# A second home for r, k, w of odd units through the second chunk, and low parts of weights computed by GpSimd

### What does this kernel compute?

```python
for t in range(S):                                   # attention, per batch and head
    cur = einsum('bhd,bhe->bhde', u[None] * kt, vt)
    y[:, :, t] = einsum('bhd,bhde->bhe', rt, state + cur)
    state = wt[:, :, :, None] * state + einsum('bhd,bhe->bhde', kt, vt)
x = y.transpose(0, 2, 1, 3).reshape(3072, 384)
x = (sigmoid(x @ w_gate) * (x @ w_val)) @ w_out      # 384 -> 1536 -> 384
h = maximum(x @ w_in, 0.0)
return (h * h) @ w_out2                              # 384 -> 2048 -> 384
```

### Which lines change?

Odd units of the first two chunks use a second buffer, now placed over x2_out, which is first written when the second chunk ends. The fetch of a unit there waits for the unit two before it, and no longer for the one directly before. The product rk0 of units 5 to 8 has a wait of its own for the sums of the unit before. The 27 low parts of the second chunk are subtracted by GpSimd behind its constants, in the same order and with the same semaphore; VectorE's calls for them are gone.

```diff
@@ -110,15 +110,14 @@
         x_hi = common.put("x_hi", [P, KC, TOK], F32R)
         x_lo = common.put("x_lo", [P, KC, TOK], F32R)
 
-        early = Region(x_at)
-        rkw_early = [early.put(f"{name}_early", [P, 2, J, D]) for name in ("rt", "kt", "wt")]
-
         rd_early = Region(common.at - 4 * TOK).put("rd_early", [HD, B, C])
-        assert early.at <= common.at - 4 * KC * TOK
         g_full = common.put("g_full", [P, 2, TOK])
         g_hi = common.put("g_hi", [P, 2, TOK], F32R)
         g_lo = common.put("g_lo", [P, 2, TOK], F32R)
+        other = Region(common.at)
+        rkw_other = [other.put(f"{name}_other", [P, 2, J, D]) for name in ("rt", "kt", "wt")]
         x2_out = common.put("x2_out", [P, KC, TOK])
+        assert other.at <= common.at
 
         w1 = Region(common.at)
         w1_hi, w1_lo, w1_raw, w1_at = [], [], [], []
@@ -168,7 +167,7 @@
 
         def rkw_of(n):
 
-            return rkw_early if in_first_chunk(n) and n % 2 == 1 else (rt, kt, wt)
+            return rkw_other if isinstance(n, int) and n < 2 * G and n % 2 == 1 else (rt, kt, wt)
 
         def rd_of(n):
             return rd_early if in_first_chunk(n) and n % 2 == 1 else rd_usual
@@ -474,8 +473,9 @@
                 c1, g1 = c + (g + 1) // G, (g + 1) % G
                 c2, g2 = c + (g + 2) // G, (g + 2) % G
                 if not (last and g + 2 >= G):
-                    wait_for(blk.sem, blk_all(n + 1))
-                    wait_for(edge_ready, n + 2)
+                    user = n if isinstance(n, int) and n + 2 <= 2 * G else n + 1
+                    wait_for(blk.sem, blk_all(user))
+                    wait_for(edge_ready, user + 1)
                     load_rkw(c2, g2)
                 if not (last and g + 1 >= G):
                     wait_for(ysm.sem, ysm.after(n, 7))
@@ -484,9 +484,8 @@
                     load_vn(c1, g1)
 
             def early_window(n):
-                used = n if n + 2 <= G else n + 1
-                sp.wait_ge(blk.sem, blk_all(used))
-                sp.wait_ge(edge_ready, used + 1)
+                sp.wait_ge(blk.sem, blk_all(n))
+                sp.wait_ge(edge_ready, n + 1)
                 load_rkw((n + 2) // G, (n + 2) % G)
                 sp.wait_ge(ysm.sem, ysm.after(n, 7))
                 load_vt((n + 1) // G, (n + 1) % G)
@@ -591,6 +590,12 @@
                                                      pattern=[[-2 * h * sign, 16 // h], [0, h]],
                                                      channel_multiplier=sign))
             assert done[0] == CONST_DONE
+
+            pool.wait_ge(wlo_ready, PARTS * THIRDS)
+            for i in range(PARTS * THIRDS, FIRST_SPLITS):
+                pool.wait_ge(whi_ready, i + 1)
+                raw, hi, lo = third_of(i)
+                nc.gpsimd.tensor_tensor(lo, raw, hi.bitcast(F32), ALU.subtract).then_inc(wlo_ready, 1)
 
 
 
@@ -1237,6 +1242,8 @@
                     if name == "rk0":
 
                         at_least(dve, sup.sem, sup.after(n - (2 if blk_order(n) is EARLY_ORDER else 3), 3))
+                        if isinstance(n, int) and G < n <= 2 * G:
+                            dve.wait_ge(blk.sem, blk_after(n - 1, "sums"))
                         tt(pairs[:, :, 0:4, :], r_[:, :, :, :], k_[:, :, :, :], MUL).then_inc(blk.sem, 1)
                     elif name == "rw":
                         tt(rw[:, :, :, :], r_[:, :, 2:4, :], w_[:, :, 1:3, :], MUL).then_inc(blk.sem, 1)
@@ -1479,13 +1486,11 @@
                 raw, hi, lo = third_of(i)
                 split_lo(lo, raw, hi, wlo_ready)
 
-            def chunk(c, m, first=False, last=False):
+            def chunk(c, m, last=False):
                 for g in range(G):
                     for slot in range(SLOTS):
                         feed(m, FPU * g + slot // 3, slot % 3)
                         attention(c, m, g, slot, last)
-                        if first and split_in_chunk(g * SLOTS + slot) is not None:
-                            weights_lo(split_in_chunk(g * SLOTS + slot))
                 split_tile(c)
 
             nc.vector.memset(att[:, :, :, :], 0.0).then_inc(clear_ready, 1)
@@ -1495,7 +1500,7 @@
             dve.wait_ge(const_ready, CONST_DONE)
             dve.wait_ge(clear_ready, 4)
             first_chunk()
-            chunk(1, 0, first=True)
+            chunk(1, 0)
             with dve.Fori(2, NC - 1) as c:
                 chunk(c, c - 1)
             chunk(NC - 1, NC - 2, last=True)
```

### Where does the old version spend its time?

The page is one execution under the profiler, slowest core; times in us unless marked ns, Lnnn a source line. Parts: engine busy times, 40 slices in busy tenths (PEclk is TensorE's granted clock), DMA queues, the critical chain, the costliest instruction groups (busy, mean ns, idle before and its releaser), DMA issues.

```text
span 1086.3 us, 25957 instructions
## 1 busy us (share of the span) xinstructions
PE 1037.5 (96%) x10296; PEld 892.2 (82%) x10296; DVE 660.1 (61%) x1711; ACT 512.1 (47%) x1133; POOL 6.2 (1%) x34
## 2 busy tenths in 40 slices
PE   4887999999999999999999999999999999999995
PEld 3776778888878887888888888999999999999995
DVE  6897997887788878887875444333333434333332
ACT  4874665655655656556555434233332333333321
POOL 2000000000000000000000000000000000000000
PEclk9899999999999999999999999999999999999998
DMA  4532111211211121112110520002001020100100
GB/s 157 181 111 62 40 38 42 65 41 39 66 41 38 38 68 38 40 47 65 47 35 2 212 80 29 30 1 59 1 18 42 1 59 1 34 25 0 29 0 29
DMA packets 63586, 52.91 MB, mean 49 GB/s; under 512 B 27120, under 2 KB 55920, under 8 KB 63472
## 3 DMA queue, kind: packets, MB, share of 16 engines
q1 hardware_dynamic: 63472, 51.32, 15.6%
HBM read 41.88 MB, written 9.44 MB: 47 GB/s over the span
## 4 chain that ended last, share of the span: by engine, by line
PE 80%; DVE 8%; ACT 5%; issue 3%; DMA 2%; SPq 2%; DVEq 0%; ACTq 0%
PE psum L784 24%; PE psum L786 23%; PE psum L785 23%; ACT rz L967 3%; PE psum L616 2%; SPq L442 2%; PE psum L608 1%; PE psum L692 1%; DVE rd L1303 1%; DMA wt<-in_w 1%; PE psum L697 1%; PE psum L726 1%; PE psum L765 1%; DVE w_lo L1458 1%; DVE g_lo L1458 1%
## 5 line engine op out<-in xcount | busy, mean ns | idle before, releaser
L942 ACT CAST g_hi<-g_full 128x512 fp32r<-128x512 f32 x168 | 104.3, 621 | 219.4 <-DVE g_full L1470 142.6
L784 PE MATMUL psum<-x_hi,w_hi 128*128 128x512 f32 x432 | 177.7, 411 | 6.6 <-DVE g_full L1470 4.3
L1523 DVE SCALAR_TENSOR_TENSOR g_full<-psum,g_full 128x512 f32<-128x512 f32 x96 | 66.5, 693 | 184.4 <-ACT g_full L1188 184.4
L786 PE MATMUL psum<-x_hi,w_lo 128*128 128x512 f32 x432 | 170.1, 394 | 0.0
L785 PE MATMUL psum<-x_lo,w_hi 128*128 128x512 f32 x432 | 169.5, 392 | 0.0
L1458 DVE TENSOR_TENSOR g_lo<-g_full,g_hi 128x512 fp32r<-128x512 f32 x168 | 115.8, 689 | 85.9 <-ACT g_hi L942 85.9
L1188 ACT ACTIVATE g_full<-psum 128x512 f32<-128x512 f32 x96 | 57.5, 599 | 194.4 <-PE psum L786 194.4
L784 PE MATMUL psum<-w_hi,g_hi 128*128 128x384 f32 x384 | 129.4, 337 | 0.7 <-DVE g_lo L1458 0.7
L786 PE MATMUL psum<-w_hi,g_lo 128*128 128x384 f32 x384 | 129.5, 337 | 0.0
L785 PE MATMUL psum<-w_lo,g_hi 128*128 128x384 f32 x384 | 129.0, 336 | 0.0
L967 ACT ACTIVATE rz<-rd,head_mask 96x256 f32<-96x256 f32 x220 | 99.9, 503 | 28.8 <-DVE rd L1303 28.6
(11 more groups left out here) (138 smaller groups left out, 1792.8 us busy)
## 6 DMA issues: line engine op xcount, KB each, us to landing
w_raw<-in_moe_w_out SPq DMA_DIRECT2D x7, 768.0 KB, 7.8
vt<-in_v SPq DMA_DIRECT2D x48, 96.0 KB
vn<-in_v SPq DMA_DIRECT2D x48, 96.0 KB, 4.1
x_scratch<-x_out SPq DMA_DIRECT2D x18, 256.0 KB, 2.5
x_in<-x_scratch SPq DMA_DIRECT2D x6, 768.0 KB, 4.3
out_y<-o_sb SPq DMA_DIRECT2D x24, 192.0 KB
rt<-in_r SPq DMA_DIRECT2D x44, 96.0 KB
kt<-in_k SPq DMA_DIRECT2D x44, 96.0 KB
```

What stands on the lines that cost most here:

```text
L784: mm(o, a_hi, b_hi, start=first, stop=False, skip_group_check=True)
L786: return mm(o, a_lo, b_hi, start=False, stop=last, skip_group_check=True)
L942: return nc.scalar.copy(hi, src).then_inc(ready, 1)
L1523: nc.vector.scalar_tensor_tensor(g_full[:, f % 2, :], psum[:, h_bank(f), :], 0.0, g_full[:, f % 2, :], op0=ALU.max, op1=MUL).then_inc(q_re ...
```

### What were the times without the change?

| | |
|---|---|
| time, median of 3 runs | 1088.38 us (1087.4 to 1088.8) |
| profiled execution, its own time | 1088.1 us |
| its span | 1086.3 us |
| TensorE busy | 1037.5 us (96%) |
| VectorE busy | 660.1 us (61%) |
| ScalarE busy | 512.1 us (47%) |
| GpSimd busy | 6.2 us (1%), 34 instructions |
| chain of waits from 76 to 100 us, by share | DMA wt<-in_w 25.1%, ScalarE rz 11.5%, SyncE's queue (L442) 11.2%, VectorE rd 7.5% |

### What happened to the run time?

About level: a run takes 0.32% more time than it did.

The kernel took 1092.0 us (median of 7 runs, 1090.8 to 1093.0) against 1088.4 us before: a ratio of 1.0032, with a 95% interval of 1.0020 to 1.0044. It is slower by 0.3%, clear of the noise. The profiled execution took 1091.4 us, with a span of 1089.4 us. One number given ahead is wrong: there are 27 thirds of the weights in all, 9 split in the first chunk and 18 in slots 5 to 22 of the second, so the trace shows 18 subtractions on GpSimd and not 27. At 0.684 us each, 12.3 us of instructions left VectorE: nine between the level products of units 4 and 5 and nine between those of units 5 and 6.

The account below looks back on a forecast made before the run. TensorE bounds the kernel nearly everywhere, but waits for a late VectorE in the second chunk. Gains of 5.5 us (loads) and 2 us (subtractions) sum to 7.5 us, from 1088.4 to about 1081 us, range 1075.5 to 1086.

Parts of the forecast that it names:

- The loads: Second chunk, unit 5: fetching r, k and w a unit sooner ends VectorE's wait and the clock's dip, 5 to 6.5 us.
- The subtractions: Second chunk: moving low-part subtractions to GpSimd relieves a nearly full VectorE; at most about 5.6 us, counted as 2 us.
- that 5%: Second chunk: each GpSimd subtraction holds VectorE's operand path for twice 0.68 us, giving 1092.6 us; chance 5%.
- the count of 27: Second chunk: 27 subtractions of 0.68 us, 18.5 us, leave VectorE.
- the third unit of the prediction's sum: Last of three second-chunk units said to hold the subtractions; it exceeds a later unit by 0.6 us.

### Why was the prediction wrong?

**The main cause.** Subtractions on GpSimd, whose operands lie in SBUF, held up VectorE instructions that also read two operands from SBUF and began while one of them ran. In the changed kernel 13 such instructions were longer by 1.0 to 1.1 us each, 13.7 us together, and two more by 0.3 us, against 12.3 us of subtractions taken from VectorE (18 of 0.684 us). With the loads changed alone (the second home and the earlier fetch, VectorE keeping its subtractions) the kernel took 1081.9 us, a gain of 6.8 us; with the subtractions moved alone it took 1097.5 us, a loss of 8.9 us; with both, 1092.0 us against 1088.4. Idle subtractions on GpSimd, whose result nobody reads and with VectorE's own kept, cost 10.3 us on top of the loads, and idle fills that read nothing cost 0.1 us.

The Trainium skill, SBUF — State Buffer, in the section on the two separate sides of SBUF, states that VectorE and GpSimd share a port pair under an exclusive lock, that a VectorE operation with two SBUF inputs takes it against a GpSimd operation that reads SBUF, and that the other then blocks for the whole instruction. The traces agree: all stretched instructions have two SBUF operands, the eight predicated copies with one operand in PSUM kept their 2.56 us, fills stretched nothing, and where VectorE came first it was GpSimd's subtraction that grew, to 2.14 us from 1.27.

**The loads: right, and a little too small.** The prediction said that the fetch of unit 5's r, k and w a unit earlier removes 5.4 us of VectorE's wait, 4.3 us of TensorE's and a dip of the granted clock, 5 to 6.5 us on the path. All three went, and the loads alone gained 6.8 us. A unit is two heads of a chunk of 128 steps, units 4 to 7 are the second chunk, and each unit begins on TensorE with its level products. Their start, read from the traces, shows where the gain arises (us):

| | unit 4 | unit 5 | unit 6 | unit 7 | unit 8 |
|---|---|---|---|---|---|
| before | 98.0 | 125.1 | 152.4 | 177.3 | 205.9 |
| loads alone | 92.2 | 119.2 | 146.5 | 171.5 | 199.5 |
| both (the change) | 92.5 | 122.1 | 152.3 | 178.4 | 206.4 |
| loads and idle subtractions | 92.2 | 122.9 | 154.6 | 180.8 | 208.7 |

With the loads alone the lead is 5.8 us at unit 4 and 6.4 at unit 8, and 6.6 us at the end of the profiled executions (6.8 between the medians). Half a microsecond of it is there at unit 3 already (63.3 against 63.9 us), behind a stretch of lower clock in the first chunk that the kernel before had and the loads alone had not; the other kernels of this case have it or not, whatever their loads, so it is not shown to follow from them. Units 4 to 6 are as long as before.

**The subtractions: the sign was wrong.** The prediction counted 2 us of gain, on the ground that VectorE was nearly full and would be relieved, without a row for what GpSimd does to VectorE beside it, and gave 5% to GpSimd holding VectorE's operands. That step failed: the move cost 8.9 us by itself, and 10.1 us on top of the loads (1092.0 against 1081.9). The time did come out near the 1092.6 us of that 5%, but by luck, since its sum was not the right one: it had 27 operations, each stretching VectorE by 0.68 us more than it saved, and only 5.4 us from the loads. What happened is fewer and shorter stalls: 18 operations, 13 instructions stretched by 1.06 us on average and two by 0.29, 14.3 us in all, which is 2.0 us more than the 12.3 saved and not 18.5. The rest of the loss has other sources, told below. The loop behind the count of 27 runs from 9 to 26: 9 pieces of the weights (thirds) are split in the first chunk and 18 in the second, nine in each of two units, so the third unit of the prediction's sum held none.

**Why the kernel loses more than VectorE.** These are the stretches from the second half of one unit's level products to that of the next (ending at units 5, 6 and 7), first of the loads alone, then of the change; the columns are start and end, length, the busy times of TensorE, its weight loads, VectorE, ScalarE and GpSimd, then TensorE's granted clock.

```profile
93.30:120.50 27.20, 24.46 (x327) 20.07 (x327) 24.82 (x71) 18.22 (x43) 0.00 (x0) 1.00 0.13 38
120.50:147.80 27.30, 24.48 (x326) 20.06 (x326) 25.27 (x71) 18.24 (x43) 0.00 (x0) 1.00 0.13 38
147.80:172.80 25.00, 24.43 (x330) 20.08 (x330) 20.48 (x63) 13.74 (x34) 0.00 (x0) 1.00 0.08 18
```

```profile
93.75:123.65 29.90, 24.54 (x327) 20.09 (x327) 27.31 (x62) 18.50 (x43) 13.05 (x9) 0.99 0.12 35
123.65:153.87 30.22, 27.11 (x327) 22.12 (x327) 26.47 (x62) 18.33 (x43) 13.06 (x9) 0.90 0.12 34
153.87:179.73 25.86, 25.71 (x326) 21.10 (x326) 19.87 (x62) 13.83 (x34) 0.00 (x0) 0.94 0.07 17
```

In the first stretch VectorE has 9 instructions fewer and is busy 2.5 us longer, and the stretch is 2.7 us longer; in the second it is busy 1.2 us longer, again with 9 fewer. That is 3.7 us of the 10.1 that the kernel loses against the loads alone. (It is more than 2.0 because instructions in a row overlap by some 0.08 us, so that a subtraction taken away frees 0.60 us and not 0.68.) The chain of waits that ends last shows which of the stalls count. In each of these two stretches it passes through two of the stretched instructions, with 2.2 us of stall: tb and total (1.35 and 1.27 us, from 114.1 us), then tb and rf (1.36 and 1.34 us, from 144.1 us).

TensorE stood idle for 5.4 of 29.9 us in the first stretch, against 2.7 of 27.2. In the next two the granted clock is 0.90 and 0.94, where it stayed at 1.00 with the loads alone, and TensorE needs 2.6 and 1.3 us more for the same products. The clock is at its lower level, 1.2 GHz, from 123.0 to 129.8 us, just behind a wait of 3.2 us, and the chain passes there through TensorE's products at 0.43 us each, which are 0.23 at the full clock. With the idle subtractions the clock dips in the same two stretches, and with the fills it dips nowhere in the chunk. That the dips follow from TensorE's longer waits is what the order of events suggests; no run changed the clock alone. Nor does every dip cost time: in the kernel before, the stretch from 126.35 to 153.65 us had a clock of 0.94 and took 27.3 us, as long as the same stretch of the loads alone at 1.00.

By unit 8 the change is 6.9 us behind the loads alone. Of the 9.7 us between their profiled spans, 2.8 us come later: one more clock dip at 311 to 314 us (1.5 us), and about 0.7 us at the start of each of two chunks. The kernel with the subtractions moved alone has losses of about this size there too; that with the idle subtractions has not. Their cause stays open.

### What carries over to other kernels?

Before moving a two-operand operation from VectorE to GpSimd, look at what VectorE does beside it. Here predicated copies with one operand in PSUM ran on undisturbed, but an instruction with two operands in SBUF stood still for what was left of GpSimd's, up to 1.1 us of its 1.3 us for 128x512, however small it was itself. Each such meeting is to be counted as a possible stall. A stall of this kind is found by comparing the duration of one instruction with the same one elsewhere, since no wait names it. Parts of a change that seem to help the same engine are worth timing apart: here one gained 6.8 us and the other lost 8.9.

### What did the runs show of the hardware that was not expected?

A VectorE instruction of 128x96 that takes 0.25 us took 1.32 us behind a GpSimd subtraction: the stall has the length of what is left of GpSimd's instruction and not of VectorE's own size. In the three kernels with subtractions on GpSimd 47 instructions were stretched, and each by 0.13 to 0.15 us less than was left of GpSimd's instruction when it began; the four with 0.43 us left grew by 0.29 us. The stall shrank with GpSimd's instruction, from about 1.1 us beside subtractions of 128x512 (1.27 us alone) to 0.35 to 0.65 us beside those of 128x384 (0.83 us alone), and was zero beside fills of 128x384 (0.42 us).
